# Dynamic convolution with a gated layer on one core: two 128-row products replaced by a pair of 64-row products

## What was changed

The low part of the weights times the 64 remaining rows of `a` was the fifth product, of 128 rows, for gate and for val each: its contraction holds 64 rows of the high part of `a` and 64 of the low part. Now it contracts only the 64 rows of the high part. For gate these are rows 0 to 63 of `a_rem` (the upper half of the array), for val rows 64 to 127 of a new tile `a_val` (the lower half), which holds the same high part there. Both come at the end of the step, one behind the other, into two PSUM banks, so that gate is signalled done only behind the first eight products. ScalarE writes the high part of the 64 rows twice (four copies of a tile instead of two); VectorE puts the low parts in rows 64 to 127 of `a_rem` in both of its instructions. To make room in SBUF, the two output tiles `y` take the place of the raw `w_out`, and GpSimd's first sum waits until that has been split.

```diff
@@ -48,6 +48,7 @@
     TURN = FC - 3
     MAX_AT = 3
     EXP_AT = (8, 10)
+    HI_PARTS = 5
     APARTS = 3
     EPS = 1e-9
     assert D == P + REM and N == 512 and PAD <= 2 * TI and FC % HB == 0
@@ -89,13 +90,15 @@
         a_hi = [sb(f"a_hi{i}", [P, N], F32R) for i in range(2)]
         a_lo = [sb(f"a_lo{i}", [P, N], F32R) for i in range(2)]
         a_rem = [sb(f"a_rem{i}", [P, N], F32R) for i in range(2)]
+        a_val = [sb(f"a_val{i}", [P, N], F32R) for i in range(2)]
 
         sig = [sb(f"sig{i}", [P, N], F32) for i in range(2)]
         hid = [sb(f"hid{i}", [P, N], F32) for i in range(2)]
         h_hi = [sb(f"h_hi{i}", [P, N], F32R) for i in range(HB)]
         h_lo = [sb(f"h_lo{i}", [P, N], F32R) for i in range(HB)]
         y_parts = sb("y_parts", [P, TI, 2, D], F32)
-        y = [sb(f"y{i}", [P, TI, D], F32) for i in range(2)]
+
+        y = [w2_raw[:, TI * i:TI * (i + 1)] for i in range(2)]
 
         def bank(name):
             return ctx.enter_context(nc.psum_tensor(name, [P, 512], F32))
@@ -269,6 +272,8 @@
 
             def add_y(pair, i):
                 pool.wait_ge(y_copied, 4 * pair + 2 * (i + 1))
+                if isinstance(pair, int) and pair == 0:
+                    pool.wait_ge(w2_lo_done, 1)
                 wait(pool, stored[i], 16 * pair)
                 pool.tensor_tensor(y[i][:], y_parts[:, :, 0], y_parts[:, :, 1], ALU.add).then_inc(y_done, 1)
 
@@ -313,8 +318,9 @@
                 else:
                     for low in range(2):
                         rows = slice(low * REM, (low + 1) * REM)
-                        act.copy(swapped(a_rem[i][rows, :], low),
-                                 bank[rows, 0:N // 2].rearrange("p (m n) -> p m n", m=2)).then_inc(a_hi_done, 1)
+                        turned_rem = bank[rows, 0:N // 2].rearrange("p (m n) -> p m n", m=2)
+                        act.copy(swapped(a_rem[i][0:REM, :], low), turned_rem).then_inc(a_hi_done, 1)
+                        act.copy(swapped(a_val[i][REM:P, :], low), turned_rem).then_inc(a_hi_done, 1)
 
             def sigmoid(s, k):
 
@@ -421,20 +427,19 @@
                 conv_instruction(dve, i, n, rows).then_inc(conv_step, 1)
 
             def a_parts_lo(pair, i, half):
-                done = APARTS * (2 * pair + i)
+                done = HI_PARTS * (2 * pair + i)
                 bank = turn_bank(pair, i, half)
                 if half == 0:
                     dve.wait_ge(a_hi_done, done + 1)
                     dve.tensor_tensor(a_lo[i][:], bank[:], a_hi[i][:].bitcast(F32), ALU.subtract)\
                         .then_inc(a_lo_done, 1)
                 else:
-                    dve.wait_ge(a_hi_done, done + 3)
-                    for low in range(2):
+                    dve.wait_ge(a_hi_done, done + HI_PARTS)
+                    for low, hi in ((0, a_rem[i]), (1, a_val[i])):
                         rows = slice(low * REM, (low + 1) * REM)
-                        other = slice((1 - low) * REM, (2 - low) * REM)
-                        dve.tensor_tensor(swapped(a_rem[i][other, :], low),
+                        dve.tensor_tensor(swapped(a_rem[i][REM:P, :], low),
                                           bank[rows, 0:N // 2].rearrange("p (m n) -> p m n", m=2),
-                                          swapped(a_rem[i][rows, :], low).bitcast(F32),
+                                          swapped(hi[rows, :], low).bitcast(F32),
                                           ALU.subtract).then_inc(a_lo_done, 1)
 
             def hidden(s, k):
@@ -547,20 +552,22 @@
 
                 j = k % FC
                 cols = slice(j * P, (j + 1) * P)
-                for g, ps, done in ((0, gate_ps(k), gate_done), (1, val_ps(k), val_done)):
+                for g, ps in ((0, gate_ps(k)), (1, val_ps(k))):
                     if g == 0:
                         wait(pe, hid_done, s - 1)
                     else:
                         wait(pe, sig_done, s)
                     terms = ((w1_hi[:, 0, g, cols], a_hi[i]), (w1_lo[:, 0, g, cols], a_hi[i]),
-                             (w1_hi[:, 0, g, cols], a_lo[i]), (w1_hi[:, 1, g, cols], a_rem[i]),
-                             (w1_lo[:, 1, g, cols], a_rem[i]))
+                             (w1_hi[:, 0, g, cols], a_lo[i]), (w1_hi[:, 1, g, cols], a_rem[i]))
                     for n, (w, a) in enumerate(terms):
                         if isinstance(s, int) and (s, g) == (0, 0) and n in (0, 2, 3):
 
                             pe.wait_ge(*{0: (a_hi_done, 1), 2: (a_lo_done, 1), 3: (a_lo_done, APARTS)}[n])
-                        mm = pe.matmul(ps[:], w, a[:], start=(n == 0), stop=(n == len(terms) - 1))
-                    mm.then_inc(done, 1)
+                        pe.matmul(ps[:], w, a[:], start=(n == 0), stop=False)
+                pe.matmul(gate_ps(k)[:], w1_lo[0:REM, 1, 0, cols], a_rem[i][0:REM, :],
+                          start=False, stop=True, tile_position=(0, 0)).then_inc(gate_done, 1)
+                pe.matmul(val_ps(k)[:], w1_lo[REM:P, 1, 1, cols], a_val[i][REM:P, :],
+                          start=False, stop=True, tile_position=(REM, 0)).then_inc(val_done, 1)
 
             def down(pair, k):
 
```

## The program it belongs to

```python
# x: 4 x 4096 x 192, weight_gen: 4 x 4096 x 8 x 7
w = np.exp(weight_gen - weight_gen.max(-1, keepdims=True))
w = w / (w.sum(-1, keepdims=True) + 1e-9)
a[b, s, h, :] = sum over k of w[b, s, h, k] * x_pad[b, s + k, h, :]   # 8 heads of 24, 6 zero rows ahead
a = a.reshape(16384, 192)
gate = 1 / (1 + np.exp(-(a @ w_gate)))    # w_gate, w_val: 192 x 1536
val = a @ w_val
out = (gate * val) @ w_out                # w_out: 1536 x 192
```

## The kernel as it stood

| | |
|---|---|
| time, median of 3 (lowest to highest) | 1408.25 us (1407.71 to 1408.53) |
| profiled execution, span | 1407.9 us |
| PE (TensorE products) busy | 1352.3 us, 96% |
| PEld (TensorE weight loads) busy | 1180.4 us, 84% |
| DVE (VectorE) busy | 1000.5 us, 71% |
| ACT (ScalarE) busy | 566.5 us, 40% |
| POOL (GpSimd) busy | 122.6 us, 9% |
| mean granted TensorE clock | 0.998 |

### Its profile

How to read it: one execution, slowest core, us unless ns; L and a number is a source line. 1 busy time by engine, 2 the same in 40 slices (tenths; PEclk the granted TensorE clock), 3 DMA queues, 4 the chain that set the end, 5 groups by cost and what they waited for, 6 DMA issues and landing times.

```text
span 1407.9 us, 19738 instructions
## 1 busy us (share of the span) xinstructions
PE 1352.3 (96%) x7104; PEld 1180.4 (84%) x7104; DVE 1000.5 (71%) x1398; ACT 566.5 (40%) x942; POOL 122.6 (9%) x70
## 2 busy tenths in 40 slices
PE   0699999999999999999999999999999999999998
PEld 0588888888888888888888888888888888888887
DVE  3978777767777767776767777776776767777753
ACT  1354444434444443444443344443434443434443
POOL 2613000000000000000000000000000000000000
PEclk9999999999999999999999999999999999999999
DMA  4400111101011010101101011100101101011000
GB/s 130 181 29 12 42 38 39 39 0 67 11 39 39 21 46 11 64 15 39 39 0 67 11 39 39 39 28 11 67 11 39 39 0 67 11 39 39 12 12 12
DMA packets 14047, 52.21 MB, mean 37 GB/s; under 512 B 1497, under 2 KB 5077, under 8 KB 13777
## 3 DMA queue, kind: packets, MB, share of 16 engines
q1 hardware_dynamic: 14032, 52.02, 10.6%
HBM read 39.43 MB, written 12.58 MB: 37 GB/s over the span
## 4 chain that ended last, share of the span: by engine, by line
PE 93%; DVE 2%; DMA 2%; POOL 1%; issue 1%; ACT 1%; SPq 0%; ACTq 0%; DVEq 0%; POOLq 0%
PE up_ps L562 62%; PE y_ps L574 20%; PE y_ps L577 9%; DMA x_in<-in_x_dram 2%; PE turn_ps L539 1%; DVE h_lo L448 1%; PE turn_ps L542 0%; POOL tap_x L192 0%; POOL acc L197 0%; DVE hid L444 0%; DVE w_parts L467 0%; ACT h_hi L327 0%; ACT gen L305 0%; DVE acc L197 0%; DVE top L390 0%
## 5 line engine op out<-in xcount | busy, mean ns | idle before, releaser
L444 DVE TENSOR_TENSOR hid<-up_ps,sig 128x512 f32<-128x512 f32 x384 | 264.9, 690 | 303.3 <-PE up_ps L562 190.1
L574 PE MATMUL y_ps<-w_parts,h_hi 128*128 128x384 f32 x1536 | 462.7, 357 | 3.0 <-DVE h_lo L448 3.0
L327 ACT CAST h_hi<-hid 128x512 fp32r<-128x512 f32 x384 | 238.8, 622 | 496.4 <-DVE hid L444 496.4
L577 PE MATMUL y_ps<-w_parts,h_lo 128*128 128x192 f32 x1536 | 385.5, 251 | 0.0
L322 ACT ACTIVATE sig<-up_ps 128x512 f32<-128x512 f32 x384 | 229.7, 598 | 269.4 <-PE up_ps L562 269.4
L448 DVE TENSOR_TENSOR h_lo<-hid,h_hi 128x512 fp32r<-128x512 f32 x384 | 270.1, 703 | 72.4 <-ACT h_hi L327 69.7
L562 PE MATMUL up_ps<-a_hi,w_hi 128*128 128x512 f32 x768 | 311.5, 406 | 3.0 <-DVE a_rem L435 1.5
L577 PEld LDWEIGHTS y_ps<-w_parts,h_lo 128*128 128x128 f32 x1536 | 292.9, 191 | 13.8
L562 PE MATMUL up_ps<-a_rem,w_hi 128*128 128x512 f32 x768 | 304.4, 396 | 0.0
L574 PEld LDWEIGHTS y_ps<-w_parts,h_hi 128*128 128x128 f32 x1536 | 289.1, 188 | 17.8 <-DVE h_lo L448 3.6
L562 PE MATMUL up_ps<-a_hi,w_lo 128*128 128x512 f32 x768 | 303.3, 395 | 0.0
(11 more groups left out here) (42 smaller groups left out, 332.5 us busy)
## 6 DMA issues: line engine op xcount, KB each, us to landing
x_in<-in_x_dram SPq DMA_DIRECT2D x30, 960.0 KB
out_dram<-y SPq DMA_DIRECT2D x31, 384.0 KB, 2.4
gen<-in_weight_gen_dram SPq DMA_DIRECT2D x1, 1792.0 KB, 13.1
gen<-in_weight_gen_dram SPq DMA_DIRECT2D x1, 1568.0 KB, 9.5
w_raw<-in_moe_w_out_dram SPq DMA_DIRECT2D x1, 1152.0 KB, 15.4
x_in<-in_x_dram SPq DMA_DIRECT2D x1, 768.0 KB
x_in<-in_x_dram SPq DMA_DIRECT2D x4, 139.5 KB
x_in<-in_x_dram SPq DMA_DIRECT2D x1, 384.0 KB
```

The source lines that it names most:

```text
L327: act.copy(h_hi[k % HB][:], hid[k % 2][:]).then_inc(h_hi_done, 1)
L444: dve.tensor_tensor(hid[k % 2][:], val_ps(k)[:], sig[k % 2][:], ALU.mult).then_inc(hid_done, 1)
L574: pe.matmul(y_ps[:, b, 0:2 * D], h_hi[k % HB][:, cols], w2_parts[:, j].rearrange("p a d -> p (a d)"), start=(j == 0), stop=False, skip_gro ...
L577: mm = pe.matmul(y_ps[:, b, 0:D], h_lo[k % HB][:, cols], w2_parts[:, j, 0], start=False, stop=(j == FC - 1), skip_group_check=True)
```

## Timing with the edit

Slower: a run takes 4.0% more time than it did.

The change made the kernel slower: 1466.45 us (median of 4 runs, 1465.78 to 1467.99) beside 1408.39 us of the kernel before in the same comparison, ratio 1.0403 with a 95% interval of 1.039 to 1.0417. The profiled execution spans 1464.0 us, 56 us more than before.

What follows compares the result with a forecast made beforehand. TensorE was taken to bound the kernel, with 93% of the chain; one up slot less a step, 88 us, gives 1320 us, and giving back 12 us and at most 3 us led to 1333 us, 8 times in 10 between 1316 and 1395 us.

Steps and rivals of the forecast that it cites:

- 0.03 us a step, 12 us in all: At the pair on TensorE: estimated extra time for the second weight load or the change from whole array to halves.
- The likeliest case: Whole kernel: one up slot fewer per step on TensorE, little given back, 1333 us; chance of faster 0.80.
- The way to the other side: TensorE empties at each change between whole and half array, 0.16 us each; net 0.09 us a step, 1443 us; slower 0.16.
- the two halves run side by side: At the step's end on TensorE: the two 64-row products overlap in the array's halves, so one of ten slots goes.
- The worth of a slot: TensorE's up products in every step: one slot less saves 0.23 us x 384 steps = 88 us, all on the path.
- the 1320 us of the sum: Whole kernel: the time after taking off 88 us for the slots, before anything is given back.
- The late gate and ScalarE's two more copies: Near a tile's end: hid's delay and the copies (0.75 us) eat 1.45 of 1.6 us to spare; almost no wait.
- at most 3 us: At the tiles' ends: the most that waits for the next tile's remaining rows cost over 31 tiles.

## Looking back

### Why the prediction was wrong

**The main cause.** In every step TensorE now changes from products in the whole array to 64-row products in its halves and back. This visit to the half array costs 0.37 us a step beyond the product's own slot, and the pair saves only one slot of 0.23 us. Two control kernels price both. With the pair made whole products again and all else of the change kept, the kernel took 1413.57 us, so that 53 us of the loss of 57 us are the half array. With one whole product in place of the pair (the low weights of val's last 64 rows left out) it took 1342.18 us in one run, and a plain step, one without transposes, 3.22 us; with the pair it takes 1466.45 us and 3.59 us. So the visits cost 124 us, the slot saved is worth 71 us, and the difference is the 53 us. Three more kernels, of one run each, bear it out. With only one of the two 64-row products the time was 1470.89 us, so the second is free. With the pair issued twice in one visit it was 1558.28 us, 0.24 us a step more, an ordinary slot. With the two products in two visits it was 1699.56 us, 233 us more than the change or 0.61 us a step: the slot and another 0.37 us.

**The step that failed.** The prediction took the change of form for nearly free: it allowed "0.03 us a step, 12 us in all" for the second weight load or the change from whole array to halves, with the remark that no row priced it. No run shows the 0.03 us; the measured term is 0.37 us in a plain step, 124 us over the kernel. The likeliest case was thus built on the one quantity for which there was no row. The prediction did work out a price from its rows, 0.16 us for each emptying of the array, and that case came within 24 us of the measured time; but it got a chance of 0.16 only, and the stated range ended below it.

**The way to the other side had the place right and the parts wrong.** It put the loss at two emptyings of 0.16 us less the slot, 0.09 us a step, and 1443 us; a plain step grew by 0.14 us. At the change to the pair the weight load starts 0.31 us behind the start of the last whole product, 0.08 us before its recorded end, and the next product's record starts 0.09 us later than in the stream. So the standing shown there is 0.09 us and not 0.16 us. The first records behind each change are also about 0.11 us longer than their like in the stream (0.50 against 0.39 us for the pair, 0.44 against 0.33 us for the first down product). This fits a load that the stream hides behind the product ahead and that here stands in the open, which the prediction left out; the ends of product records are modelled, so how the 0.19 us of a change divides is inferred. That the whole came near, 0.16 us against 0.19 us, is in part luck.

The Trainium skill, page "TensorEngine Tiling (Array Packing)", section "Key Properties", says that a change of tiling mode drains TensorE, while a change of tile within a mode does not. The trace fits both: 0.19 us are lost at each change, and where the pair is issued twice, the weight loads of the second pair run beside the first. That the loss at the change is the draining itself is not shown.

**That the two halves run side by side held.** Both products start within 0.01 us of each other and last the same, and dropping one of them gained nothing.

**The worth of a slot held in the plain step only.** Nine whole products give plain steps of 3.22 us instead of 3.45 us, the 0.23 us foretold. But the kernel so cut took 1342.18 us, 71 us and not 88 us less than with ten. Some 6 of the missing 17 us lie in the step with the transposes, which stays at 3.86 us: VectorE's convolution, which they wait for, is done only 0.14 us before they start. Some 7 us lie in the first two tiles, and the rest in the first and last step of each tile. So by this kernel even a free change of form would have led to about 1342 us, not to the 1320 us of the sum. Whether the late gate or VectorE's own work makes the convolution late was not tried apart.

**The late gate and ScalarE's two more copies cost little, as said, but not where it was said.** `hid` starts about 0.66 us behind the recorded end of the last up product instead of 0.09 us, and steady steps don't feel it: with whole products in the same late order a steady tile takes 41.98 us, its end included, as in the kernel before. Val's products wait for the sigmoid of the step just before theirs (not of the step before last), and in the changed kernel it is done 1.46 us ahead of them. The "at most 3 us" for waits over 31 tiles' ends comes near the 4 us measured by luck: steady tiles' ends show none, and most of the 4 us lie at one place, where a single exponential of 3.2 us on ScalarE stands ahead of the copies.

### What to carry to other kernels

Count changes between whole and half array before counting products: here each cost 0.19 us in an otherwise dense stream, and a pair of 64-row products saves 0.23 us, so a visit with one pair loses 0.14 us a step. By these numbers two pairs in one visit would come out ahead of four whole products (2 x 0.23 against 0.37); that is an estimate, and no run replaced four products so. In a trace, look whether the weight load of the next product starts together with the product ahead of it; where it starts only at that product's end, the stream is broken, even if TensorE's busy share stays at 96%. And where no row prices a new form of instruction, a price worked out from the rows is a better middle for a forecast than zero: here the recorded length less the distance from start to start, 0.16 us a change, gave 1443 us, and almost nothing a change 1333 us, where 1466 us were measured.

### What the runs showed of the hardware that was not expected

The busy share of TensorE says nothing of this loss: it is 96% before and after, since the records of the half products are 0.498 us long (0.39 us for the whole ones) and cover the time that is lost. The share of the weight loads shows it, 84% before, 83% with one whole product in place of the pair and 74% after, with the idle time put down to "issue". The records show when the load starts and not what it waits for inside TensorE; that the array runs empty first is inferred from the load starting near the recorded end of the product ahead.
